# One expert tile of batch 0 computed during the routing of batch 1

**Trace summary.** How to read it: one execution, slowest core, us unless ns; L and a number is a source line. 1 busy time by engine, 2 the same in 40 slices (tenths; PEclk the granted TensorE clock), 3 DMA queues, 4 the chain that set the end, 5 groups by cost and what they waited for, 6 DMA issues and landing times. The chain is left out here.

```text
span 683.4 us, 10503 instructions
## 1 busy us (share of the span) xinstructions
PE 651.2 (95%) x3372; PEld 531.4 (78%) x3373; DVE 320.9 (47%) x829; ACT 207.3 (30%) x409; POOL 213.7 (31%) x120
## 2 busy tenths in 40 slices
PE   7999999668999999999999989999999999999997
PEld 6777878556888888887877658888888888888886
DVE  4899888477464453543637775442221112311112
ACT  3566554303124334344112653142211122111110
POOL 0000001235558769798524845460000000000000
PEclk9999999969999999999999999999999999999999
DMA  8665347227456566668444224110010000100001
GB/s 300 230 217 169 126 139 282 79 94 259 158 168 205 186 229 224 211 215 290 153 140 130 88 92 154 63 61 1 1 61 1 1 0 1 56 6 1 0 1 61
DMA packets 35409, 82.91 MB, mean 121 GB/s; under 512 B 3362, under 2 KB 7714, under 8 KB 35364
## 3 DMA queue, kind: packets, MB, share of 16 engines
q1 hardware_dynamic: 17952, 40.46, 16.6%
q10 hardware_dynamic: 15492, 35.56, 15.4%
q0 software_dynamic: 1920, 6.29, 2.9%
HBM read 67.35 MB, written 14.94 MB: 120 GB/s over the span
## 5 line engine op out<-in xcount | busy, mean ns | idle before, releaser
L722 POOL TENSOR_TENSOR w<-raw,w 128x1024 fp32r<-128x1024 f32 x56 | 132.4, 2405 | 47.4 <-ACT w L820 47.3
L1757 DVE SCALAR_TENSOR_TENSOR act_t<-psum,act_t 128x512 fp32r<-128x512 f32 x48 | 33.2, 691 | 189.9 <-ACT act_t L1094 189.9
L820 ACT ACTIVATE w<-raw 128x1024 fp32r<-128x1024 f32 x64 | 67.4, 1058 | 131.0 <-PE psum L599 61.3
L1094 ACT ACTIVATE act_t<-psum 128x512 fp32r<-128x512 f32 x48 | 28.7, 598 | 216.0 <-PE psum L599 216.0
L597 PE MATMUL psum<-un_t,wc 128*128 128x512 f32 x192 | 74.8, 390 | 1.4 <-DVE un_t L1684 1.4
L597 PE MATMUL psum<-wc,act_t 128*128 128x512 f32 x192 | 75.6, 394 | 0.0
L599 PE MATMUL psum<-wc,act_t 128*128 128x512 f32 x192 | 74.8, 390 | 0.0
L598 PE MATMUL psum<-wc,act_t 128*128 128x512 f32 x192 | 74.8, 389 | 0.0
L598 PE MATMUL psum<-un_t,wc 128*128 128x512 f32 x192 | 74.7, 389 | 0.0
L599 PE MATMUL psum<-un_t,wc 128*128 128x512 f32 x192 | 74.7, 389 | 0.0
L874 ACT ACTIVATE prob<-prob,top 128x256 f32<-128x256 f32 (+1 forms) x96 | 46.3, 482 | 49.8 <-DVE top L1399 49.3
(11 more groups left out here) (273 smaller groups left out, 1117.2 us busy)
## 6 DMA issues: line engine op xcount, KB each, us to landing
raw<-in_moe_w ACTq DMA_DIRECT2D x60, 512.0 KB, 4.2
k_win<-in_k SPq DMA_DIRECT2D x8, 768.0 KB, 5.4
raw<-in_moe_w_ch SPq DMA_DIRECT2D x12, 512.0 KB, 3.3
v_win<-in_v SPq DMA_DIRECT2D x8, 704.0 KB, 4.2
xs<-x_sorted SPq DMA_DIRECT2D x17, 256.0 KB, 4.3
y_sorted<-ys SPq DMA_DIRECT2D x16, 256.0 KB, 3.6
q_t<-in_q SPq DMA_DIRECT2D x8, 384.0 KB, 3.4
out<-u SPq DMA_DIRECT2D x12, 256.0 KB, 2.0
```

The source lines that it names most:

```text
L722: nc.gpsimd.tensor_tensor(w[:, slot, 1, m, at_:at_ + PIECE], raw[:, n % RING, :], w[:, slot, 0, m, at_:at_ + PIECE].bitcast(f32), ALU.subt ...
L820: nc.scalar.activation(w[:, slot, 0, m, at_:at_ + PIECE], raw[:, n % RING, :], ACT.Copy).then_inc(high_done, 1)
L1094: nc.scalar.activation(act_t[n % 2][:, 0, :], bank(act_bank(n)), ACT.Relu).then_inc(act_high, 1)
L1757: nc.vector.scalar_tensor_tensor(act_t[n % 2][:, 1, :], bank(act_bank(n)), 0.0, act_t[n % 2][:, 0, :].bitcast(f32), ALU.max, ALU.subtract) ...
```

**Old kernel.**

- time, median of 3 runs: 682.66 us (677.92 to 691.0)
- time of the profiled execution: 685.23 us
- its span in the trace: 683.4 us
- granted TensorE clock, mean: 0.983
- TensorE matmul busy: 651.2 us (95%)
- VectorE / ScalarE / GpSimd busy: 320.9 / 207.3 / 213.7 us
- moved by DMA: 82.91 MB, mean 121 GB/s

**Computes.**

```python
# q, k, v: (2, 8, 768, 64); n_global = 8, n_local = 96
x = windowed_attention(q, k, v)        # softmax over 8 global and 96 local keys, ALiBi bias
x = x.transpose(0, 2, 1, 3).reshape(2, 768, 512)
# mixture of experts: 8 experts, w1 (8, 512, 1024), w2 (8, 1024, 512)
for b in range(2):
    prev = -1
    for s in range(768):
        fresh = argmax(x[b, s] @ w_gate)
        new = s == 0 or sigmoid(x[b, s] @ w_local) < 0.5
        e = fresh if new or prev < 0 else prev   # a token may keep the expert of the one before
        prev = e
        out[b, s] = softmax(x[b, s] @ w_gate)[e] * (relu(x[b, s] @ w1[e]) @ w2[e])
# Fourier mixing over tokens and features, then a feed-forward layer of width 2048
u = out + real(fft(fft(out, axis=1), axis=2))
y = u + relu(layernorm(u) @ w_ch1) @ w_ch2
```

**Modification.** Up to 128 tokens of batch 0 for expert 0 become tile 0, in rows 0 to 127 of `x_sorted` (all areas move up by 128 rows), and no longer need the control list. The rest of expert 0's tokens, of both batches, form tiles of their own from tile 1 on. The tile's matmuls stand in fixed places between the stages of batch 1's routing; ScalarE does its copies and rectification, VectorE its low halves, two of them inside `control`. The last two chunks of its second product come after the transposes of tile 1. The zeroing of row lists moves from behind the attention's loads into four parts among them. SyncE loads the first four pieces of expert 1's weights ahead of the tile. ScalarE splits expert 1's weights only after `first_counted`. Part of batch 0's shares is computed earlier. Filler matmuls are placed anew.

```diff
-SLOTS = NT + E
+SLOTS = NT + E + 2
...
+            pool.wait_ge(first_tile_cleared, 16)
             for t in range(NT):
                 if t % ST == 0:
                     pool.wait_ge(slots_ready, t // ST + 1)
                 pool.indirect_dma_start(x_sorted[:, :], bass.IndirectOffsetOnAxis(ap=slots[:, t:t + 1], axis=0),
-                                        x_att[:, t, :], None).then_inc(scattered, 16)
+                                        x_att[:, t, :], None).then_inc(first_scattered if t < ST else scattered, 16)
...
# SyncE
                     load_values(g, v_loaded[g % 2])
+                    if g - 2 < CLEAR_STEPS:
+                        clear(g - 2)
...
+            for n in range(RING):
+                sp.wait_ge(rest_done, RING + n + 1)
+                sp.dma_start(raw[:, n, :], w1_d[:, 1:2, n, :].rearrange("p e f -> p (e f)")
+                             ).then_inc(raw_loaded[n], 16)
+            sp.wait_ge(heads_cleared, 16 * CLEAR_STEPS)
+            sp.wait_ge(results_cleared, 16 * CLEAR_STEPS)
+            sp.wait_ge(first_scattered, 16 * ST)
+            sp.dma_start(xs[0][:, :], x_sorted[0:P, :]).then_inc(xs_loaded[0], 16)
+            sp.wait_ge(rows_ready, 1)
+            first_rows = [row_of(j) for j in range(1, 3)]
+            sp.wait_ge(scattered, 16 * ST)
+            load_tile(first_rows[0], 1)
             sp.wait_ge(xs_turned, 1)
-            load_tile(row_of(2), 0)
+            load_tile(first_rows[1], 0)
...
# ScalarE, behind the attention
             gate_exponentials(1)
+            first_tile_high()
+            first_tile_hidden(0)
+            first_tile_turned(0)
+            first_tile_hidden(1)
+            first_tile_turned(1)
...
+            act.wait_ge(first_scattered, 16 * ST)
+            act.wait_ge(scattered, 16 * ST)
+            act.wait_ge(first_counted, 1)
+            expert(1, 1)
             act.wait_ge(ctl_ready, 1)
-            for n in range(2):
-                act.wait_ge(xs_loaded[n], 16)
-            expert(1, 1)
...
# VectorE, behind the attention
-            for stage in (take_logits, below_top, best_codes, choose_fresh, take_flags, run_in_tiles, take_ends,
-                          run_over_tiles, all_codes, hot_codes, take_counts, rank_all, place):
+            for stage in (take_logits, below_top, best_codes, choose_fresh):
+                stage(1)
+            first_tile_low()
+            for stage in (take_flags, run_in_tiles, take_ends, run_over_tiles, all_codes, hot_codes, share_sums,
+                          take_counts, rank_all, place):
                 stage(1)
             control()
             place_results()
-            share(0)
+            share(1)
+            first_results()
...
-            x_tile(0, 0)
-            share(1)
-            first_results()
             x_tile(1, 1)
-            rectify(0, 0, 0)
-            rectify(0, 0, 1)
-            tile_step(0, 0, 2)
+            first_tile_result()
+            x_tile(2, 0)
+            rectify(1, 1, 0)
+            rectify(1, 1, 1)
+            tile_step(0, 1, 2)
             mirrored_rows()
-            tile_step(0, 1, 2)
...
# VectorE, inside control: ahead of the rows of the tiles, and behind them
+                first_tile_rest(0)
...
                 v.tensor_copy(ctl[:, CTL_ROW], ctl_f[:, CTL_ROW]).then_inc(rows_ready, 1)
+                first_tile_rest(1)
...
+            def first_tile_rest(z):
+                hi, lo = (hid_t[:, x, 4 * z:4 * z + 4, :].rearrange("p c n -> p (c n)") for x in (0, 1))
+                dve.wait_ge(hid_t_high, z + 1)
+                nc.vector.tensor_tensor(lo, bank(2 + z), hi.bitcast(f32), ALU.subtract).then_inc(hid_t_ready, 1)
...
# TensorE, behind the attention
                 turn_x(len(X_FILLS) - 1)
+                turn_tile(0, 0, 16)
                 for t in range(4, ST):
                     sum_last(t)
+                keep_busy(5, bank(0))
...
-            for stage in (turn_flags, ends_to_row, carry_to_column, codes_to_columns, rank_tokens):
-                stage(1)
...
-            pe.wait_ge(slots_ready, 2)
-            keep_busy(7)
-            pe.wait_ge(rows_ready, 1)
-            keep_busy(8)
+            turn_flags(1)
+            pe.wait_ge(rest_done, WPIECES // 2)
+            pe.wait_ge(xs_t_ready, 1)
+            up(0, 0, 0, 0, range(1))
+            ends_to_row(1)
+            up(0, 0, 0, 0, range(1, 2))
+            carry_to_column(1)
+            codes_to_columns(1)
+            rank_tokens(1)
...
+            pe.wait_ge(rest_done, WPIECES)
+            up(0, 0, 0, 0, range(2, NC))
+            up(0, 0, 1, 0, range(NC - 1))
+            turn_first_hidden(0)
+            up(0, 0, 1, 0, range(NC - 1, NC))
+            turn_first_hidden(1)
+            pe.sem_inc(hid_turned, 1)
+            for c in range(NF - 2):
+                if c % 4 == 0:
+                    pe.wait_ge(hid_t_ready, c // 4 + 1)
+                second_product(0, 0, c)
+            keep_busy(6)
             pe.wait_ge(ctl_ready, 1)
+            keep_busy(5)
...
-            keep_busy(7)
-            turn_tile(0, 0, 16)
-            keep_busy(3)
-            first_up(0, 0)
             turn_tile(1, 1, 16)
-            up(0, 0, 1, slot_of(0))
+            for c in range(NF - 2, NF):
+                second_product(0, 0, c)
+            first_up(1, 1)
+            turn_tile(2, 0, 32)
+            up(1, 1, 1, slot_of(1))
             mirror_rows()
-            first_up(1, 1)
-            tile_step(0, 0, 2)
+            first_up(2, 0)
             tile_step(0, 1, 2)
```

More of the change, by code:

```diff
@@ L22 @@
 NF = F // P
-SLOTS = NT + E
+SLOTS = NT + E + 2
 HALVES_LEAST = NT // 2
 AREA = (NT + 1) * P
+LEFT_OVER = SLOTS + 1 - 2 * HALVES_LEAST
+CLEAR_STEPS = 4
 WIN, GLB = 96, 32
@@ L55, in constants @@
     slope = -8.0 * 2.0 ** (-8.0 * (np.arange(H) + 1) / H)
+    first_row = AREA * np.arange(E) + 2 * P
     row = np.concatenate([
@@ L58, in constants @@
         E - np.arange(E),
-        AREA * np.arange(E) + P,
+        np.where(np.arange(E) > 0, first_row, P),
+        first_row,
         P * np.arange(NT),
@@ L97 @@
 _at = 0
-for _name, _n in (("slope", B * H), ("code", E), ("area", E), ("full", NT), ("slot", SLOTS), ("slot_row", SLOTS),
+for _name, _n in (("slope", B * H), ("code", E), ("area", E), ("first_row", E), ("full", NT), ("slot", SLOTS), ("slot_row", SLOTS),
                   ("expert", E), ("later", E - 1), ("twos", SLOTS // 2), ("sign", E - 1), ("run", E * ST)):
@@ L237, in build @@
     upto = [rr(f"upto{b}", [P, E, ST]) for b in range(B)]
+    sorted_first = rr("sorted_first", [P, E])
+    in_first_tile = rr("in_first_tile", [P, ST])
     area = rr("area", [P, E])
@@ L267, in build @@
     hid_t = rc("hid_t", [P, 2, NF, P], f32r)
+    hid = [None, rc("hid1", [P, F])]
+    assert route_start <= rc.next and rc.next + 12288 <= rg.next
+    x2_at = rc.next
     xs = [rc(f"xs{n}", [P, DM]) for n in range(2)]
     xs_t = [rc(f"xs_t{n}", [P, 2, NC, P], f32r) for n in range(2)]
-    hid = [rc(f"hid{n}", [P, F]) for n in range(2)]
+    hid[0] = rc("hid0", [P, F])
     ys = [rc(f"ys{n}", [P, DM]) for n in range(2)]
@@ L362, in build @@
         heads_cleared = sem("heads_cleared")
+        first_tile_cleared = sem("first_tile_cleared")
+        first_scattered = sem("first_scattered")
+        first_hid_turned = sem("first_hid_turned")
         results_cleared = sem("results_cleared")
@@ L624, in _, with clear @@
                              ).then_inc(raw_loaded[n], 16)
+            left_over = y_sorted[2 * HALVES_LEAST * P:, :].rearrange("(n p) d -> p n d", p=P)
+            heads = x_sorted[P:, :].rearrange("(e n p) d -> p e n d", e=E, p=P)
+            def clear(step):
+                first, end = (step * LEFT_OVER // CLEAR_STEPS, (step + 1) * LEFT_OVER // CLEAR_STEPS)
+                sp.dma_start(left_over[:, first:end, :], zeros[:, :].unsqueeze(1).broadcast_to([P, end - first, DM])
+                             ).then_inc(results_cleared, 16)
+                first, end = (step * E // CLEAR_STEPS, (step + 1) * E // CLEAR_STEPS)
+                sp.dma_start(heads[:, first:end, 0:1, :].rearrange("p e n d -> p e (n d)"),
+                             zeros[:, :].unsqueeze(1).broadcast_to([P, end - first, DM])).then_inc(heads_cleared, 16)
+            sp.wait_ge(zeros_ready, 1)
+            sp.wait_ge(zeros_ready, 1)
+            sp.dma_start(x_sorted[0:P, :], zeros[:, :]).then_inc(first_tile_cleared, 16)
             sp.wait_ge(choice_ready, 1)
@@ L645, in _ @@
                     load_values(group, g_loaded[2])
[L648 to L657, removed]
+                sp.wait_ge(attention_done, 1)
+                for step in range(CLEAR_STEPS):
+                    clear(step)
             def row_of(j):
-                return nc.sync.value_load(ctl[0:1, ds(CTL_ROW.start + j, 1)], min_val=0, max_val=E * AREA - P)
+                return nc.sync.value_load(ctl[0:1, ds(CTL_ROW.start + j, 1)], min_val=0, max_val=E * AREA)
```

(156 more changed lines are left out.)

83 lines of the change are left out of this document (27 added, 56 removed).

**After the run.** Faster: a run takes 1.4% less time than it did.

The kernel after takes 670.44 us, median of four runs (666.65 to 676.47), against 682.19 us (677.92 to 691.0) for the kernel before. The ratio is 0.9862 with a 95% interval of 0.9814 to 0.9911, so about 9.4 us or 1.4% faster (6.1 to 12.7 us by the interval). The medians lie 11.75 us apart, but the ratio goes by the fast runs alone, and the 691.0 us of the kernel before is a slow one. The profiled execution took 670.89 us, its span is 669.0 us, and the mean granted clock is 0.992.

What follows compares the result with a forecast made beforehand. A chain of small steps, mostly on VectorE, bounds the kernel where the change acts. One 12.25 us tile step less, against a longer chain, brings tile 1's step 9.4 to 14.4 us earlier, likeliest 12: 670.7 us, between 664 and 679.

Steps and rivals of the forecast that it cites:

- One tile step less, 12.25 us: In the nearly full TensorE stretch after the routing: 15 tiles and some 1.4 us remain instead of 16, 12.25 us each.
- the case of a 17th tile: Splitting expert 0's tokens leaves an extra tile, costing 12.25 us again, total about 684 us; no chance of its own given.
- The start of tile 1's step without the change, 187.88 us: Starting point for the gain: the second tile step's transposes in the kernel before, read at 187.88 us.
- The longer chain, 6 us, to a list complete near 158.7 us: Batch 1's routing: two chunks about 1 us, two low halves about 5 us; list complete near 158.7 instead of 152.7.
- From the list to tile 1's first matmul 5.3 us: Behind the list: result rows and shares 2.5 us, counts and tile 1's split about 3 us; start near 164.
- From tile 1's first matmul to the step 9.5 to 14.4 us: Tile 1's start to its step's transposes: 14.4 us before, 3.02 of it idle; allowed 9.5 to 14.4.
- The step at 173.5 to 178.5 us: Tile 1's step begins at 173.5 to 178.5 instead of 187.88 us: gain 9.4 to 14.4, likeliest 12.
- No price for the zeroing: Zeroing of the row lists, 4.5 MB, goes under the attention and was given no cost.
- Expert 1's weights just in time: At the start of the expert tiles, expert 1's weights should come just in time; no size given.

Runs made afterwards that it cites:

- the kernel before with too many fillers: Kernel before plus 52 filler matmuls in batch 1's routing, shares and counts ahead of tile 0's split, expert 1's weights held until the counts are done: 691.41 us, ratio 1.0162.

**Why the prediction was right, and two of its terms wrong.**

Tile 0 is the tile of up to 128 tokens of batch 0 for expert 0 that no longer needs the control list; the control list is what VectorE computes at the end of batch 1's routing and what every other tile waits for. The time of a tile's step is here that of its transposes of the hidden layer. The prediction took one step out of what follows the list, added what the tile puts onto the chain of the routing, and so forecast tile 1's step at 173.5 to 178.5 instead of 187.88 us and a gain of 9.4 to 14.4 us, likeliest 12.

The main cause of the gain is the tile itself. Before, 16 tile steps of 12.3 us each followed the routing of batch 1. Now 15 do and 6 matmuls of 0.228 us, because 42 of the first tile's 48 matmuls run while VectorE works out the routing. With the same kernel, but the tile's matmuls put behind the control list and fillers in their place, it took 677.77 us, against 670.44 us with the tile in the gap; the kernel before took 679.41 us beside the one and 682.19 us beside the other. In that kernel it takes 22.74 us from tile 1's transposes to its step, with the tile in the gap 13.25 us. So of the ratio's 1.4%, 0.98% hangs on where these matmuls stand (0.996 against 0.9862), and the intervals of the two ratios, 0.9932 to 0.9988 and 0.9814 to 0.9911, do not overlap. The other 0.4% was not taken apart. In that kernel's trace tile 1's step comes at 180.34 us, 2.4 us ahead of the undisturbed kernel before; it still has tile 0's input transposed early and fewer fillers behind the list.

- **One tile step less, 12.25 us: right.** The second and third traces of the kernel before show 12.29 us from one step to the next. The number of tiles did not change: 128 transposes of the hidden layer before, 8 + 120 after, 8 to a tile. So the case of a 17th tile, about 684 us, did not come.
- **The start of tile 1's step without the change, 187.88 us: wrong.** It was read from one trace of before. Two more traces show 182.73 and 182.76 us. In the first, GpSimd began its 2.4 us splits at 161.74 us, among VectorE's last small operations, and a product of 128 x 6 elements took 2.13 instead of 0.17 us; TensorE then idled 3.02 us and its clock fell to 0.67 from 170 to 175 us. The Trainium skill ("SBUF — State Buffer", section "SBUF: two separate sides") says that an operation of VectorE with two inputs in SBUF and one of GpSimd that reads SBUF exclude each other on a shared pair of ports for the whole instruction. That trace agrees: the product ended at 162.03 + 2.13 = 164.16 us, and GpSimd's first split at about 161.74 + 2.4 = 164.1 us.
- **The longer chain, 6 us, to a list complete near 158.7 us: mis-sized.** It was estimated as 1 us for the two chunks between the routing stages and 5 us for the low halves inside the list. Measured at a clock of 1.00, the chunks cost nothing (batch 1's slots come 9.87 us behind the last gate sums with them, 9.88 us in the kernel before with fillers and the same clock), and the list took 12.24 instead of 9.60 us, so 2.6 us; with the two low halves behind the list it took 9.72. In all, gate sums to list took 22.1 us, against 19.9 to 20.0 before. In the second trace of the kernel after, at a clock of 0.67, it took 24.8 us, 4.9 more than before. That its list began at 158.72 us, as forecast, is in part luck: the attention had ended 1.4 us later.
- **From the list to tile 1's first matmul 5.3 us: right,** 5.87 us in both traces. This is the other side of the longer chain: the kernel before takes 6.98 to 8.67 us from its list to tile 0's first matmul, with 20 filler instructions on the way where now 10 stand. So the 2.6 us put into the list come back in part or in full.
- **From tile 1's first matmul to the step 9.5 to 14.4 us: right at its lower end,** 9.88 us (160.50 to 170.38). 14.4 us was the disturbed first trace of before. Undisturbed it took 9.67 us there too (160.77 to 170.44).
- **The step at 173.5 to 178.5 us: too late for one trace (170.38), right for the other (174.46).** The error in it and the error in the 187.88 us are of one sign, so the difference came out nearly right: predicted 9.4 to 14.4 us, measured 182.7 - 170.4 = 12.3 and 182.7 - 174.5 = 8.3 us. The gain in the ratio, 9.4 us, is the lower end of what was predicted. That the predicted 670.7 us met 670.44 is luck: it is 12 us less than 682.66, the median of three runs of the kernel before, one of them 691.0 us. In two later series of 19 executions the kernel before had medians of 680.6 and 679.41 us, and a gain of 12 us from there would have been 667.4 to 668.6 us.
- **No price for the zeroing: right.** With it put back behind the loads the kernel took 668.73 us, ratio 0.9826 (0.9781 to 0.9871), not to be told from the kernel after.
- **Expert 1's weights just in time: right.** The longest wait of TensorE for a split of the weights is 0.7 us in the first trace of the kernel after and 0.5 us in the second.
- **Fillers and order are not the gain.** The kernel before, with fillers in the routing and expert 1's weights held until VectorE's counts were done, took 680.61 us (1.0001 to 1.0047 of before). Its first step came at 169.48 us, only 1 us ahead of the undisturbed kernel before. That 1 us is still there at its last step (353.5 against 354.6 us in the third trace of before) and gone at the end (677.3 against 676.8); why is open. What the order does is to rule out the disturbed start, which cost 5.2 us where it was traced. How often it happens is not known: it was in one of three traces.

Between the last tile step and the end the first trace of the kernel after takes 326.3 us, the second 322.4, and those of before 322.2 to 323.3. The first shows a clock of 0.74 from 360 to 380 us, the second 1.00. The same fall (0.74, and 326.5 us) stood in the trace of the kernel with only the zeroing put back, and in none of the three of before. But it needs no tile in the gap: the kernel before with too many fillers shows it too, 0.70 from 380 to 400 us, and takes 328.3 us there. Whether the change makes it likelier, and takes back 3 us in those executions, stays open.

**What to carry to other kernels.**

Work that needs no result of a serial chain can be run in the chain's gaps, if the engine that carries it sits idle there and little of it is put onto the chain. Here 2.6 us more on the list took a step of 12.3 us away behind it, and the next step came 12.3 us earlier in one trace and 8.3 in the other. But each wait of the chain for the moved work makes the chain as slow as that engine's clock: at 0.67 the same list was complete 2.7 us later, beside 1.4 us of a later attention.

Read the anchor of a prediction from more than one execution where small operations of VectorE stand near the start of long ones of GpSimd. In the one trace where GpSimd started 1.5 us earlier, the step came 5 us later.

Cost a filler by its row. One that stands for an expert matmul must take its 0.228 us; a filler of 256 fp32 columns took twice that, and turned three of the experiments into measurements of the filler.

**What was not expected of the hardware.**

- A product of 128 x 6 elements on VectorE took 2.13 us instead of 0.17 while GpSimd worked on fp32 tiles of 128 x 1024; two operations with one tensor input took 2.43 and 1.91 us instead of 0.22 and 0.16. All three ended when a split of GpSimd ended.
- The low clock did little to the kernel before in its gap. At 0.50 from 140 to 145 us in all three traces, the slots came 10.31 to 10.41 us behind the last gate sums and the list 9.60 to 9.61 us behind the slots, on which VectorE alone works. With fillers in the gap and the clock at 1.00 it was 9.88 and 9.62 us.
- The same program met different clocks in the same place: the kernel after had 1.00 or 0.67 from 140 to 150 us, and 0.74 or 1.00 from 360 to 380 us, and the two executions still ended within 0.14 us of each other. The Trainium skill ("TensorE: Matmul & The Clock Gate", Part 1) says that the number of matmuls that run at the low clock at the start of one and the same kernel varies from run to run. These traces show the like in the middle of a kernel, with 1.00 and 0.67 from 140 to 150 us.
